# Channel attention and two MLPs: a new order at the change of MLPs, a split copy, and a relayed wait in nearly every step

### What is the reference?

```python
def _attn_ref(q, k, v, tau):                  # q, k, v: (1, 6016, 256)
    qn = q / (np.linalg.norm(q, axis=1, keepdims=True) + 1e-06)
    kn = k / (np.linalg.norm(k, axis=1, keepdims=True) + 1e-06)
    s = kn.transpose(0, 2, 1) @ qn / tau      # 256 x 256
    s = s - s.max(-1, keepdims=True)
    a = np.exp(s)
    a /= a.sum(-1, keepdims=True) + 1e-09
    return (v @ a).astype(np.float32)

def _moe_ref(x, w_in, w_out):                 # w_in 256 x 2048, w_out 2048 x 256
    h = x @ w_in
    g = h * np.cos(h)
    return (g @ w_out).astype(np.float32)

def _moe2_ref(x, w_in, w_out):
    h = x @ w_in
    g = h * (1.0 / (1.0 + np.exp(-h)))
    return (g @ w_out).astype(np.float32)

def reference(q, k, v, tau, ...):
    x = _attn_ref(q, k, v, tau)[0]
    x = _moe_ref(x, moe_w_in, moe_w_out)
    return _moe2_ref(x, moe2_w_in, moe2_w_out)
```

### What does the change do?

The relays stand in steps 4 to 41 of the first MLP and 48 to 91 of the second, all at place 1; before, they stood in one step of four, from step 6 and from step 50 on, at places 0, 1, 2 in turn. Where the second MLP takes over, all three lists have another order. From the second tile of the second MLP on, the high part of the x forms is taken in two operations (three slots in step 2 of a tile, four in step 3) in place of one (seven slots in step 2).

```diff
@@ -57,8 +57,8 @@
     ALL = M1 + T2 * STEPS
     LAST = ALL + 2
 
-    RELAYS = [*range(6, M1 - 2, STEPS), *range(M1 + 6, ALL, STEPS)]
-    RELAY_AT = {q: (n + 1, n % 3) for n, q in enumerate(RELAYS)}
+    RELAYS = [*range(4, M1 - 2), *range(M1 + 4, ALL)]
+    RELAY_AT = {q: (n + 1, 1) for n, q in enumerate(RELAYS)}
 
     def width(q):
         return N[q // STEPS]
@@ -247,6 +247,7 @@
         sin_loaded = sem("sin_loaded")
         sqrt_loaded = sem("sqrt_loaded")
         xf_part_ready = sem("xf_part_ready")
+        xf_hi_part = sem("xf_hi_part")
         head_hi_ready = sem("head_hi_ready")
         head_x_ready = sem("head_x_ready")
         plain_hi_ready = sem("plain_hi_ready")
@@ -528,6 +529,17 @@
                     else:
                         act.wait_ge(p_done[3], STEPS * (t - 1))
                     nc.scalar.activation(xf_hi[:, t % 2, :, 0:n], form[:, 1:8, 0:n], ACT.Copy).then_inc(xf_hi_ready, 1)
+
+                def hi_of_form_part(t, part):
+                    n = N[t]
+                    if part == 0:
+                        act.wait_ge(form_landed, 16 * (t + 1))
+                        act.wait_ge(p_done[3], STEPS * (t - 1))
+                    else:
+                        act.wait_ge(form_sum, 3 * (t + 1))
+                    slots, done = ((slice(0, 3), xf_hi_part), (slice(3, 7), xf_hi_ready))[part]
+                    nc.scalar.activation(xf_hi[:, t % 2, slots, 0:n], form[:, slots.start + 1:slots.stop + 1, 0:n],
+                                         ACT.Copy).then_inc(done, 1)
 
                 def move_fold(f):
                     act.wait_ge(fold_ready, 2 * f + 1)
@@ -822,8 +834,8 @@
 
                 def second_mlp(q):
                     t, s = q // STEPS, q % STEPS
-                    if s == 2 and t + 1 < T1 + T2:
-                        hi_of_form(t + 1)
+                    if s >= 2 and T1 < t < T1 + T2 - 1:
+                        hi_of_form_part(t + 1, s - 2)
                     if in2(q - 1):
                         silu_ps(q - 1)
                     if in2(q - 2):
@@ -854,22 +866,22 @@
                 silu_ps(M1)
                 s1(M1 + 1)
                 silu(M1)
+                s2(M1 + 1)
                 hi_of_g(M1 - 1)
+                s3(M1 + 1)
+                hi_of_form(T1 + 1)
                 hi_s(M1)
-                hi_of_form(T1 + 1)
-                s2(M1 + 1)
-                s3(M1 + 1)
                 silu_ps(M1 + 1)
                 s1(M1 + 2)
-                hi_13(M1)
-                hi_24(M1)
                 silu(M1 + 1)
                 s2(M1 + 2)
+                move_x(T1 - 1, 0)
+                hi_13(M1)
+                move_x(T1 - 1, 1)
+                hi_24(M1)
+                s3(M1 + 2)
                 hi_s(M1 + 1)
-                move_x(T1 - 1, 0)
-                move_x(T1 - 1, 1)
                 hi_13(M1 + 1)
-                s3(M1 + 2)
                 for q in range(M1 + 3, LAST + 1):
                     second_mlp(q)
 
@@ -904,6 +916,8 @@
 
                 def lo_of_form(t):
                     n = N[t]
+                    if t >= T1 + 2:
+                        dve.wait_ge(xf_hi_part, t - T1 - 1)
                     dve.wait_ge(xf_hi_ready, t + 1)
                     nc.vector.tensor_tensor(xf_lo[:, t % 2, :, 0:n], form[:, 1:8, 0:n], xf_hi[:, t % 2, :, 0:n],
                                             ALU.subtract).then_inc(xf_ready, 1)
@@ -1302,12 +1316,20 @@
                 c12(M1)
                 gate(M1 - 1)
                 lo_of_g(M1 - 1)
+                c22(M1 + 1)
                 t13(M1)
                 lo_s(M1)
                 t2(M1)
-                c22(M1 + 1)
+                c12(M1 + 1)
                 t4(M1)
-                for q in range(M1 + 2, LAST + 1):
+                lo_13(M1)
+                lo_24(M1)
+                c22(M1 + 2)
+                lo_s(M1 + 1)
+                t13(M1 + 1)
+                t2(M1 + 1)
+                t4(M1 + 1)
+                for q in range(M1 + 3, LAST + 1):
                     second_mlp(q)
 
             @block.tensor
@@ -1624,14 +1646,30 @@
                 hidden(3, M1)
                 output1(M1 - 2, (0,))
                 hidden(1, M1 + 1)
-                output1(M1 - 2, (1, 2, 3, 4, 5, 6, 7))
+                output1(M1 - 2, (1, 2))
                 hidden(6, M1 + 1)
                 hidden(2, M1 + 1)
                 hidden(5, M1 + 1)
                 hidden(7, M1 + 1)
+                output1(M1 - 2, (3, 4))
                 hidden(4, M1 + 1)
-                output1(M1 - 1, range(8))
-                for q in range(M1 + 2, LAST):
+                output1(M1 - 2, (5, 6, 7))
+                hidden(3, M1 + 1)
+                output1(M1 - 1, (0, 1))
+                hidden(1, M1 + 2)
+                output1(M1 - 1, (2, 3))
+                hidden(6, M1 + 2)
+                output1(M1 - 1, (4, 5))
+                hidden(5, M1 + 2)
+                output1(M1 - 1, (6, 7))
+                output2(M1, (3, 1))
+                hidden(7, M1 + 2)
+                output2(M1, (2,))
+                hidden(2, M1 + 2)
+                output2(M1, (7, 5, 4))
+                hidden(4, M1 + 2)
+                output2(M1, (6,))
+                for q in range(M1 + 3, LAST):
                     second_mlp(q)
```

### Where does the old version spend its time?

How to read it: one execution, slowest core, us unless ns; L and a number is a source line. 1 busy time by engine, 2 the same in 40 slices (tenths; PEclk the granted TensorE clock), 3 DMA queues, 4 the chain that set the end, 5 groups by cost and what they waited for, 6 DMA issues and landing times. The chain is left out here.

```text
span 1057.7 us, 20831 instructions
## 1 busy us (share of the span) xinstructions
PE 1033.3 (98%) x8574; PEld 1021.8 (97%) x8574; DVE 943.9 (89%) x1031; ACT 800.6 (76%) x865; POOL 34.5 (3%) x52
## 2 busy tenths in 40 slices
PE   9999799999999999999999899999999999999998
PEld 8978799999999999999998899999999999999998
DVE  7979799999999999998887599999999999999986
ACT  7877768778787788787786576886887787787764
POOL 0056000000000000000000000000000000000000
PEclk9999999999999999999999999999999999999999
DMA  8830010330330321304138201101101101101000
GB/s 280 279 102 20 1 56 12 120 130 1 130 128 4 130 75 57 130 19 162 50 131 318 110 1 42 30 11 41 39 3 41 41 1 42 41 1 36 21 21 16
DMA packets 17516, 76.01 MB, mean 72 GB/s; under 512 B 1808, under 2 KB 4880, under 8 KB 15376
## 3 DMA queue, kind: packets, MB, share of 16 engines
q1 hardware_dynamic: 17424, 74.72, 20.1%
HBM read 47.71 MB, written 27.00 MB: 71 GB/s over the span
## 5 line engine op out<-in xcount | busy, mean ns | idle before, releaser
L1317 PE MATMUL banks<-g_hi,w1out 128*128 128x256 f32 (+1 forms) x736 | 206.7, 281 | 3.8 <-DVE w1out L964 1.9
L1320 PE MATMUL banks<-g_lo,w1out 128*128 128x256 f32 (+1 forms) x736 | 206.8, 281 | 0.3
L1321 PE MATMUL banks<-g_hi,w1out 128*128 128x256 f32 (+1 forms) x736 | 206.3, 280 | 0.0
L1317 PE MATMUL banks<-g_hi,o2w 128*128 128x256 f32 (+1 forms) x672 | 188.2, 280 | 3.7 <-DVE g_lo L1075 2.2
L1317 PE MATMUL banks<-xf_hi,h2w 128*128 128x256 f32 (+1 forms) x672 | 188.3, 280 | 2.4 <-ACT s_part L604 1.7
L1320 PE MATMUL banks<-g_lo,o2w 128*128 128x256 f32 (+1 forms) x672 | 188.3, 280 | 0.4
L1320 PE MATMUL banks<-xf_lo,h2w 128*128 128x256 f32 (+1 forms) x672 | 188.2, 280 | 0.0
L1321 PE MATMUL banks<-xf_hi,h2w 128*128 128x256 f32 (+1 forms) x672 | 188.2, 280 | 0.0
L1321 PE MATMUL banks<-g_hi,o2w 128*128 128x256 f32 (+1 forms) x672 | 187.8, 279 | 0.0
L1317 PE MATMUL banks<-xf_hi,h1w 128*128 128x256 f32 (+1 forms) x638 | 179.5, 281 | 5.1 <-DVE work L1031 1.9
L1320 PE MATMUL banks<-xf_lo,h1w 128*128 128x256 f32 (+1 forms) x638 | 178.2, 279 | 0.0
(11 more groups left out here) (156 smaller groups left out, 2323.5 us busy)
## 6 DMA issues: line engine op xcount, KB each, us to landing
w_scr<-w_split SPq DMA_DIRECT2D x8, 1792.0 KB, 8.8
qk_raw<-qk SPq DMA_DIRECT2D x23, 512.0 KB, 4.6
h2w<-w_scr SPq DMA_DIRECT2D x4, 1792.0 KB, 7.1
o2w<-w_scr SPq DMA_DIRECT2D x4, 1792.0 KB, 8.6
form<-v_tiles SPq DMA_DIRECT2D x11, 512.0 KB, 4.8
x_scr<-xo SPq DMA_DIRECT2D x11, 512.0 KB, 2.9
form<-x_scr SPq DMA_DIRECT2D x11, 512.0 KB, 4.1
y_tiles<-xo SPq DMA_DIRECT2D x11, 512.0 KB, 5.0
```

What stands on the lines that cost most here:

```text
L1317: nc.tensor.matmul(out, w_hi, m_hi, start=start, stop=False, skip_group_check=True)
L1320: nc.tensor.matmul(out, w_hi, m_lo, start=False, stop=False, skip_group_check=True)
L1321: return nc.tensor.matmul(out, w_lo, m_hi, start=False, stop=stop, skip_group_check=True)
```

### What were the times without the change?

| what | value |
|---|---|
| time, median of 3 | 1060.02 us (1058.98 to 1062.06) |
| the profiled execution: its time, its span | 1059.82 us, 1057.7 us |
| TensorE busy | 1033.3 us, 98% of the span, 8574 matmuls |
| VectorE, ScalarE, GpSimd busy | 943.9 us (89%), 800.6 us (76%), 34.5 us (3%) |
| TensorE in the steps 289.0 to 331.8 and 331.8 to 413.7 us | busy 42.70 of 42.80 us, 81.90 of 81.90 us |
| TensorE in the steps 584.0 to 632.9 us | busy 45.33 of 48.90 us, granted clock 0.97 |
| waits of TensorE for `relayed` that show | 7 of 20, 2.1 us in all, 0.3 us the longest |
| largest waits of the matmuls | 2.2 us (`g_lo`, once), 1.9 us (`work`, twice), 1.7 us (`s_part`, once), 1.4 us (`xo`, once) |

### Did it help?

Change in run time: -1.6%.

The changed kernel takes 1043.49 us (median of 4 runs, 1042.01 to 1044.26), the kernel before 1059.78 us (4 runs, 1058.98 to 1062.06) beside it: a ratio of 0.984, 95% interval 0.983 to 0.986. The profiled execution took 1042.94 us, its span 1041.2 us.

The account below looks back on a forecast made before the run. The prediction took TensorE, busy 98% of the span, to bound the kernel. Gains of 4 (first MLP), 8 and 1 (second MLP) and 5 (change of MLPs), less 1.5 for relays, gave 16.5 us: 1043.5 us, range 1036 to 1055 us.

Parts of the forecast that it names:

- The second MLP: 7 to 8 us in its ten tiles: Ten relay intervals of the second MLP, 393.5 us before, were to fall to 385.5 to 386 us.
- the quick pace in three steps of four: Assumption for the second MLP: TensorE runs quick in three of four steps, giving a gain of 7 to 8 us.
- at its ends: Second MLP, outside its ten relay intervals: another 1 us gained.
- The first MLP: 4 us: Eight relay intervals of the first MLP, 331.7 us before, were to take about 327 us, all at the quick pace.
- The cost of a relay: 20 to 30 ns: Each extra relay may hold TensorE that long: 1 to 2 us over 62 further relays, taken off the gain.
- The change of MLPs: 5 us: Where the second MLP takes over, the new order was to win back 5 of 9.5 us lost.
- only helps ScalarE to be on time: The x form's high part in two operations only keeps ScalarE timely; no gain of its own in the sum.
- The way to the other side: Every further relay comes late and stalls TensorE 0.36 us: 22 us against 18 gained, 1064 us; chance of slower 0.06.
- place 0 does not help: In the kernel before, a relay at place 0 leaves TensorE at its slower pace and stalls it, by 0.36 us.

### Why was the prediction right, and where its terms were off?

The forecast was 1043.5 us and the measured time 1043.5 us. The mechanism forecast, that relays at place 1 keep TensorE at the quicker of two paces, is what the runs show. That the number fits to 0.1 us is luck: the terms are off by 1 to 2.5 us in both directions and cancel.

**The main cause** of the gain is the pace of TensorE's matmuls in the second MLP, and the relays at place 1 in nearly every step set it. (A relay is a GpSimd memset behind hidden product 1 of a step that TensorE waits for inside the output products; at place 1 four matmuls lie between, at place 0 one. A tile is four steps of 84 matmuls.) With the relays alone changed, ten tiles of the second MLP took 382.9 us against 393.5 us before, and the kernel 1044.8 us (1053.0 us for the kernel before beside it, on another occasion); with the new order and the split copy but the old relays, they took 394.3 us, and the kernel was level with the kernel before; without any relay the changed kernel took 1063.2 us, again level with the kernel before beside it, and its second MLP stayed at the slow pace.

A stream of 128x256 matmuls runs at 113.3 ns or at 117.8 ns apart, both with no gap and at a granted clock of 1.00, its upper level of 2.4 GHz. In the second MLP it went from quick to slow where hidden product 6 found ScalarE's copy of hidden product 1, which it waits for, finished only 0.15 us before: five such places in the trace of before, ten with the place alone changed, three with the new order and the old relays. Where the copy was 0.17 us or more ahead the pace stayed. But the 0.15 us does not decide it alone: in the changed kernel with relays at place 1 in one step of four, at ten places with 0.15 us only three to five matmuls were slowed, and the stream stayed quick. In the first MLP of before, it went slow behind the stall of 0.36 us that a relay at place 0 costs, in two of three cases. A relay at place 1 made a slow stream quick again within a few matmuls. In the changed kernel, with a relay in every step, the copy was 0.20 to 0.26 us ahead all through the ten tiles, so the close call did not come up there at all. Why there are two paces is not shown.

The Trainium skill, "TensorE: Matmul & The Clock Gate", section "Back-to-back issue gap", says that in a stream of weight loads and matmuls the distance is set by both together, pipelined. That fits a distance of 113.3 ns where each load is in the trace for 190 ns and each matmul for 280 ns. That there are two stable paces is what these traces show.

**The second MLP: 7 to 8 us in its ten tiles, found 10.5.** The step "the quick pace in three steps of four" was too careful: with a relay in every step, all four steps ran at 9.57 us. Its sum was too low as well: three steps of 84 matmuls at 113.3 ns and one at 117.8 ns are 38.45 us a tile, a gain of 9 us over ten tiles. The 1 us forecast "at its ends" was not found behind the last relay (31.30 us against 31.26); what lies ahead of the tiles is in the change of MLPs below.

**The first MLP: 4 us, found 1.7 between steps 6 and 38, and 0.95 ahead of them.** Its slow tiles (42.8 us, two of eight) fell to 41.4 and 41.0 us, near the forecast. But tiles already quick did not reach 40.8 us: each relay costs, and TensorE, now ahead, waits for the sums (`h`) and the copy of hidden product 1, 0.8 us once. With the relays alone changed, the same first MLP took 328.7 us between these steps in place of 330.0, and 163.7 us ahead of them in place of 164.9, so 1 us or so of each term is the difference between runs.

**The cost of a relay: 20 to 30 ns, found about 50.** A step of the second MLP took 9.573 us where 84 matmuls at 113.3 ns are 9.52. The hold itself is 30 ns; the rest is mostly in the next four matmuls, which come 118 to 120 ns apart. The changed kernel with relays at place 1 in one step of four took 38.16 us a tile in place of 38.3, and 1040.4 us in all (the 1043.5 us is of another occasion).

The timeline of the changed kernel shows such a step:

```profile
665.29 0.28 PE L1339 MATMUL banks<-g_hi,o2w 128*128 128x256 f32 x1
665.40 0.31 PE L1342 MATMUL banks<-g_lo,o2w 128*128 128x256 f32 x1
665.55 0.28 PE L1343 MATMUL banks<-g_hi,o2w 128*128 128x256 f32 x1
665.66 0.28 PE L1339 MATMUL banks<-g_hi,o2w 128*128 128x256 f32 x1
665.78 0.28 PE L1342 MATMUL banks<-g_lo,o2w 128*128 128x256 f32 x1
```

The wait for `relayed` stands before the matmul at 665.40, and the next one starts 0.15 us behind it in place of 0.11.

**The change of MLPs: 5 us, found 3.4.** The waits for the gated values' low part (2.21 us) and for the move of x (1.36 us) went, and with them the matmuls at half pace, where the granted clock of 7 us was 0.76. But the new order has waits of its own: 2.99 and 1.41 us for the copy of hidden product 1, the first because ScalarE waits 3.71 us for VectorE and keeps the copy behind that in its list, the second because three other operations stand ahead of the copy there. With the old relays the new order saved 2.6 us in the trace, too little to see in the medians.

**The split copy "only helps ScalarE to be on time".** With a relay in every step it made no difference: 38.29 us a tile with and without it.

**The way to the other side**, every further relay stalling TensorE by 0.36 us, did not happen at place 1. It does at place 0: relays there in the same steps took 1074.4 us in one run, 31 us more. But "place 0 does not help" was half wrong: in that kernel most steps ran at the quick pace with the stall on top, 9.91 us. In the kernel before, too, one relay at place 0 in the second MLP (at 751.3 us) found the stream slow and left it quick; the other three left it slow.

What stays open: why relays at place 1 in one step of four hold the pace with the new order and the split copy (38.16 us a tile) and not in the kernel before (38.82). The new order and the split copy cannot be the whole reason, as with them and the old relays the tiles behind place 1 took 38.82 us too, three times of three. In those tiles and in the kernel before each relay found the stream slow; where a tile took 38.16 us it found it quick. Whether the new order only lets the second MLP begin at the quick pace, or also holds it later, was not tried, and the two kernels with 38.16 and 38.82 us ran on different chips. Why the kernel before ranged from 1045.9 to 1067.0 us on two later occasions, when its first runs lay within 3 us, is not shown either; that it meets the quick pace in more or fewer steps is only argued. What the change is worth can therefore be more or less than 1.6% on another occasion: it was not run again beside the later ones.

### What carries over to other kernels?

Where an engine is busy all the time, divide a stretch by its count: two paces 4% apart can hide behind a busy share of 100% and a granted clock of 1.00. A wait that costs nothing by itself can change the pace of everything behind it, so a tiny extra wait may gain more than it costs; then its place and how often it comes are to be tried apart, and its own cost is measured by thinning it out. A margin that seems to explain a change of pace in one kernel has to be looked up in the others too: here ten places with the same margin kept the pace. When a new order removes a wait, look for the next operation in the list that now stands behind another engine.

### What did the runs show of the hardware?

- Streams of 128x256 matmuls, each with its own weight load, have two stable paces, 113.3 and 117.8 ns; apart from single matmuls behind a wait, long stretches show one or the other. Without relays the slow one lasted from 317 to 586 us.
- A release 0.15 us ahead of the matmul that waits for it changed the pace from quick to slow, though no wait shows, at all five such places in the second MLP of the kernel before, at all ten with the place alone changed and at all three with the new order and the old relays; at ten others, in the changed kernel with relays at place 1 in one step of four, the stream was quick again three to five matmuls later. With 0.17 us or more no change was seen there.
- A wait for a GpSimd memset that starts behind hidden product 1 costs TensorE 0.36 us one matmul behind that product, and 30 ns (about 50 with the slower matmuls behind it) four matmuls behind it.
